# Placing the logits products of a linear-attention and mixture-of-experts kernel in pairs, at other steps of a block

### Which function is being tuned?

```python
def reference(...):
    # _attn_ref: linear attention with a decaying state, per head
    state = gamma * state + k[t] v[t]^T ;  y[t] = scale * q[t] state
    x = attn_out as rows                      # 3072 tokens x 512
    # _moe_ref
    h = x @ w_in                              # 512 -> 2048
    g = s * relu(h)**2 + b
    x2 = g @ w_out                            # 2048 -> 512
    # _moe2_ref
    logits = x2 @ w_gate                      # 8 experts, 384 tokens each, assigned greedily
    out[mask_e] = relu(x2[mask_e] @ w1[e]) @ w2[e]
```

### Which lines change?

Steps of a block at which the pieces stand:

| | before | after |
|---|---|---|
| quads 0, 1, 2 of block 0 | 4, 11, 14 | 6, 11, 14 |
| quad 3 of block 0 | 2 of block 1 | 2 of block 1 |
| quads 0, 1 of blocks 1 to 4 | 6, 10 | both at 8 |
| quads 2, 3 of blocks 1 to 4 | 14, and 2 of the next block | both at 0 of the next block |
| quads of block 5 | 0 and 1 at 8, 2 and 3 after the blocks | the same |
| logits of the block before | 6 | 8 |
| inserts of block 1 | 2, 6, 10, 14 | 2, 5, 8, 12 |
| inserts of blocks 2 to 4 | 2, 6, 10, 14 | 0, 4, 8, 12 |
| first `w_og_turn` | 3 | 4 |

The waits that guard these places move with them.

```diff
-ATT_AT = [{4: 0, 8: 1, 11: 2, 14: 3}] + [{2: 0, 6: 1, 10: 2, 14: 3}] * (N_BLK - 2) + [{}]
+ATT_AT = [{4: 0, 8: 1, 11: 2, 14: 3}, {2: 0, 5: 1, 8: 2, 12: 3}] + [{0: 0, 4: 1, 8: 2, 12: 3}] * (N_BLK - 3) + [{}]
-QUAD_AT = {6: 0, 10: 1, 14: 2}
-FIRST_QUAD_AT, LAST_QUADS_AT = {4: 0, 11: 1, 14: 2}, 8
-LAST_QUAD_AT, LOGITS_AT = 2, 6
+QUADS_AT = [{6: (0,), 11: (1,), 14: (2,)}] + [{8: (0, 1)}] * (N_BLK - 1)
+LEFT_AT = [{}, {2: (3,)}] + [{0: (2, 3)}] * (N_BLK - 2)
+LOGITS_AT = 8
-W_OG_AT = {3: 0, 8: 1, 11: 2, 14: 3}
+W_OG_AT = {4: 0, 8: 1, 11: 2, 14: 3}
...
-                    if blk and f == LAST_QUAD_AT + 1:
+                    if f - 1 in LEFT_AT[blk]:
                         partial_copy(blk - 1)
...
-                    pe.wait_ge(w_og_ready, max(n - CPB - 1, 1))
+                    if n > CPB + 1:
+                        pe.wait_ge(w_og_ready, n - CPB - 1)
...
-                pe.wait_ge(state_added, adds(CPB + 1 + c if c else CPB) + 1)
+                pe.wait_ge(state_added, adds(CPB + 1 + c) + 1)
...
-                n = (blk + 2) * CPB + 2
+                n = (blk + 2) * CPB + 3
...
-                    quads = QUAD_AT if blk else FIRST_QUAD_AT
-                    if blk < N_BLK - 1 and f in quads:
-                        quad(blk, quads[f])
-                    if blk == N_BLK - 1 and f == LAST_QUADS_AT:
-                        quad(blk, 0)
-                        quad(blk, 1)
+                    for q in LEFT_AT[blk].get(f, ()):
+                        quad(blk - 1, q)
+                    for q in QUADS_AT[blk].get(f, ()):
+                        quad(blk, q)
...
-                    if blk and f == LAST_QUAD_AT:
-                        quad(blk - 1, QUADS - 1)
                     if blk and f == LOGITS_AT:
                         logits(blk - 1)
...
-                    if blk == 0 and f == min(W_OG_AT):
-                        w_og_copy(0)
```

### What did one profiled run look like?

How to read it: one execution, slowest core, us unless ns; L and a number is a source line. 1 busy time by engine, 2 the same in 40 slices (tenths; PEclk the granted TensorE clock), 3 DMA queues, 4 the chain that set the end, 5 groups by cost and what they waited for, 6 DMA issues and landing times.

```text
span 928.3 us, 18520 instructions
## 1 busy us (share of the span) xinstructions
PE 922.3 (99%) x7449; PEld 748.4 (81%) x7449; DVE 519.1 (56%) x1218; ACT 296.3 (32%) x557; POOL 229.8 (25%) x216
## 2 busy tenths in 40 slices
PE   9999999999999999999999999999999999999998
PEld 6777777778787777777777777778999999999997
DVE  6785666565665466467676765774434434434420
ACT  3454444344443452010101010101443543544521
POOL 5232322222222000001010111001443543553521
PEclk9999999999999999999999999999999999999999
DMA  9986656666665468667675767285735635635500
GB/s 335 332 312 241 236 223 243 236 225 228 242 235 195 181 241 325 239 211 231 202 238 195 249 198 229 87 262 159 237 114 181 204 117 179 205 118 177 182 35 34
DMA packets 81317, 192.93 MB, mean 208 GB/s; under 512 B 8880, under 2 KB 17584, under 8 KB 81232
## 3 DMA queue, kind: packets, MB, share of 16 engines
q1 hardware_dynamic: 77200, 178.98, 56.5%
q0 software_dynamic: 3840, 12.59, 4.1%
q10 hardware_dynamic: 192, 0.19, 0.1%
HBM read 128.54 MB, written 63.18 MB: 207 GB/s over the span
## 4 chain that ended last, share of the span: by engine, by line
PE 96%; DVE 3%; issue 0%; POOLq 0%; POOL 0%; ACT 0%; DVEq 0%
PE bank L1084 29%; PE bank L1205 27%; PE bank L1249 14%; PE bank L1264 14%; PE bank L1009 3%; PE bank L919 1%; PE bank L878 1%; PE bank L907 1%; PE bank L1225 1%; PE bank L943 1%; PE bank L1118 1%; PE bank L883 1%; PE bank L968 0%; PE bank L979 0%; PE bank L1033 0%; DVE over L1456 0%
## 5 line engine op out<-in xcount | busy, mean ns | idle before, releaser
L1084 PE MATMUL bank<-x,wi_hi 128*128 128x512 f32 x768 | 240.5, 395 | 0.0
L1084 PEld LDWEIGHTS bank<-x,wi_hi 128*128 128x128 f32 x768 | 141.8, 188 | 44.7 <-issue 10.9
L699 POOL TENSOR_TENSOR w_lo<-w_raw,w_hi 128x512 fp32r<-128x512 f32 x72 | 93.2, 1303 | 300.4 <-ACT w_hi L817 300.2
L1084 PE MATMUL bank<-x,wi_lo 128*128 128x512 f32 x384 | 149.3, 390 | 0.0
L1205 PE MATMUL bank<-wo_b,g_back 128*128 128x512 f32 x552 | 136.9, 398 | 0.0
L1335 DVE SCALAR_TENSOR_TENSOR u_sb<-u_sb,cst 128x512 f32<-128x512 f32 x96 | 79.0, 822 | 96.0 <-ACT u_sb L744 96.0
L817 ACT ACTIVATE w_hi<-w_raw 128x512 fp32r<-128x512 f32 x128 | 76.8, 637 | 155.4 <-DMA w_raw<-in_w 154.9
L1205 PEld LDWEIGHTS bank<-wo_b,g_back 128*128 128x128 f32 x552 | 100.0, 189 | 19.2 <-issue 0.8
L744 ACT ACTIVATE u_sb<-bank 128x512 f32<-128x512 f32 x96 | 57.4, 598 | 181.4 <-PE bank L1084 179.3
L1644 DVE TENSOR_TENSOR w_lo<-w_raw,w_hi 128x512 fp32r<-128x512 f32 x56 | 59.8, 1067 | 63.7 <-ACT w_hi L817 62.6
L1639 DVE SCALAR_TENSOR_TENSOR e_lo<-bank,e_hi 128x384 fp32r<-128x384 f32 x64 | 35.4, 554 | 99.6 <-ACT e_hi L855 85.7
(11 more groups left out here) (209 smaller groups left out, 1215.9 us busy)
## 6 DMA issues: line engine op xcount, KB each, us to landing
g_rows<-g_sb SPq DMA_DIRECT2D x96, 512.0 KB, 3.0
g_back<-g_rows SPq DMA_DIRECT2D x80, 512.0 KB, 3.6
w_raw<-in_w SPq DMA_DIRECT2D x128, 256.0 KB, 3.9
x_rows<-x SPq DMA_DIRECT2D x25, 256.0 KB, 4.8
g_back<-g_rows SPq DMA_DIRECT2D x16, 384.0 KB, 4.4
kT<-in_k_turned SPq DMA_DIRECT2D x22, 256.0 KB, 4.0
qT<-in_q_turned SPq DMA_DIRECT2D x22, 256.0 KB, 4.3
vin<-in_v SPq DMA_DIRECT2D x22, 256.0 KB, 3.7
```

The costliest lines, as they stand in the source:

```text
L699: pool.tensor_tensor(low, w_raw[:, (p * E_PIECES + n) % RAW, :], high.bitcast(F32), ALU.subtract).then_inc(w1_lo_done, 1)
L1084: last = pe.matmul(up[i % 2][:, :], w[:, t, fs], x[:, half, t, :], start=(n_ == 0), stop=(n_ == len(products) - 1))
```

### What were the times without the change?

| | |
|---|---|
| time, median of 3 runs (us) | 930.91 (929.75 to 931.16) |
| the profiled execution's own time (us) | 930.14 |
| its span in the trace (us) | 928.3 |
| TensorE matmuls busy | 922.3 us, 99% |
| VectorE / ScalarE / GpSimd busy | 56% / 32% / 25% |
| chain that ended last | TensorE 96%, VectorE 3% |
| L1084 (first products) in the chain | 29% |
| L1009 (`quad`) in the chain | 3% |
| granted TensorE clock | full in all 40 slices |

### Faster or slower?

The kernel needs nearly the same time, 0.19% less.

The changed kernel takes 928.41 us (median, 927.78 to 930.71) against 930.33 us (929.43 to 931.41) of the kernel before, timed beside it. The ratio is 0.9981, with a 95% interval of 0.9974 to 0.9987, so the gain is 1.2 to 2.4 us. The profiled execution took 928.14 us with a span of 926.3 us, 2.0 us less than before. The granted clock stayed full.

What follows compares the result with a forecast made beforehand. TensorE's own time was taken to bound the six blocks; pairs in blocks 1 to 4 (1.15 us), block 0 (0.14 and 0.19) and the last block (0.19 and 0.09) gave about 1.75 us, so 929.2 us, range 928.2 to 930.6.

Steps and rivals of the forecast that it cites:

- the eight pairs: Blocks 1 to 4: two new pairs of quads each, 8 in all, were to save 1.15 us.
- The regrouping of block 0: Block 0: first quad beside `w_og_parts` at step 6 saves 0.14 us, one interruption less saves 0.19 us.
- the last block: Last block: logits join the quads at 8, saving 0.19 us for an interruption and 0.09 us in the logits.
- TensorE's own time is all that counts: Six blocks: TensorE is the limit, its pieces follow without a gap; no product is removed, only passes and grouping change.
- The price of a pairing: Quads: one alone took 1.00 us, two in a row 1.85 us, so a pairing saves about 0.14 to 0.15 us.
- The price of an interruption: First products: a step alone took 2.95 us, two in a row 5.71 us, so one interruption less saves 0.19 us.
- 0.09 us for the logits: Last block: logits behind a quad took 0.28 us against 0.37 us alone, saving 0.09 us.
- moved inserts give nothing: Blocks 1 to 4: they keep their four or five interruptions, so inserts moved there give nothing.
- pairs only pay in company: Six blocks: pairings and interruptions were priced separately; blocks 1 to 4 were to keep their four or five interruptions.
- The held relu: Steps 0 and 8: relu waits for a later quad, expected hidden, as TensorE needs it two steps on.
- The strongest way to the other side: Held relu delays ScalarE and VectorE; nine places wait some 0.4 us each, about 933 us; slower by over 0.2%: 0.09.
- the 5.0 us: Six blocks: TensorE's weight loads waited for the relu only 5.0 us in the whole stretch, supporting TensorE as the limit.

### Why was the prediction right?

The forecast was 929.2 us, a gain of 1.7 us; measured were 1.9 us in the median and 1.97 us in the trace of the first products, between the first increment and the end of the last step. In absolute terms 928.41 us lies 0.8 us under the forecast, but 0.6 us of that is the starting point: the forecast began at 930.91 us, and the kernel before, timed beside the change, took 930.33 us.

**The main cause.** TensorE executes the same matmuls in fewer and larger groups. Putting the logits products of blocks 1 to 4 by twos gave 1.31 us (with the eight pairs taken apart again, and all else left, that stretch grew by 1.31 us). The regrouping of block 0 gave 0.32 us (put back alone: 0.32 us). The 0.34 us that remain of the 1.97 us are the last block's, where the logits joined the quads of step 8. That part was not put back alone in this block only, but with the logits put alone at step 6 in five blocks the stretch grew by 1.60 us, 0.32 us each, and by 0.36 us in the last block itself. Why a larger group costs TensorE less than two small ones the traces do not show; they show how much.

**That TensorE's own time is all that counts.** Right. The chain through the blocks is TensorE's piece by piece, but for 0.04 us at one insert, before and after, and no time saved in it was lost to a wait. The kernel gained 2.0 us over its whole span, so nothing downstream took it back.

**The price of a pairing, 0.14 to 0.15 us.** Slightly low; it was 0.16 us. Lone and paired quads in the chain (1.00 and 1.85 us) gave the quads' own share, 0.15 us. What they leave out is that the first products behind a lone quad are 0.04 us longer than behind an insert, and behind a pair 0.01 us (11.15, 11.11 and 11.12 us for four steps).

**The price of an interruption, 0.19 us, and 0.09 us for the logits.** The first was low. I took it from two steps apart (2.95 us each) against two in one piece (5.71 us), but that piece stood behind a quad; behind other work it takes 5.67 us. Eight more breaks, seven by a pair of quads and one by the logits, cost the first products 2.02 us, 0.25 us each (0.28 us by a pair at the place read closely: 5.68 and 5.71 us against 11.11), and five breaks by the small logits alone 0.22 us each. So the last block came out at 0.34 us and not 0.28. Where the inserts and logits were put back in their old places with the quads still paired, that error and logits that I had left out gave 2.67 us more where I expected 1.5 to 2.0.

**That moved inserts give nothing.** Right. With the inserts in their new places and the quads lone, a middle block takes 56.89 us, to the hundredth what it took before; with the quads in pairs it takes 56.55 us.

**That pairs only pay in company.** The prediction counted breaks as well as pairs, and this is what decides. With the inserts at their old steps and the quads still paired at steps of their own, the kernel took 931.05 us, no better than before (ratio 1.0006, 0.9997 to 1.0015). The pairs' gain is there and eaten by the breaks.

**The held relu.** The strongest way to the other side was that ScalarE waits at steps 0 and 8 until a quad frees its slot, and that this makes TensorE wait. ScalarE's wait is there, nine times and 36.7 us in all, and TensorE has none: its program asks for that relu two steps later, and the chain shows no piece of ScalarE and no gap behind the nine places. With 13.7 us of the wait taken away (quads ahead of the inserts) the first products took 262.28 us against 262.38. That kernel was 1.01 us longer for other reasons, of which 0.71 us, at one insert, stay unexplained.

**A row read wrongly, without harm.** I read the 5.0 us that the weight loads of the first products waited "for relu" as waits for ScalarE. They are not. Those gaps are 0.8 us each and stand behind quads and parts products, plain fp32 products with 512 columns: the load of the next weights began when the quad was over, with the quads lone, for instance, at 204.46 us behind a quad that began at 203.47 us. The same gap is put down to "issue" at one place and to the relu at another (0.84 us both). Both labels together make 19 gaps before and 9 after, exactly the number of places where first products stand right behind such a group, while ScalarE's waits for quads grew from 1 to 9. By the Trainium skill ("TensorE: Matmul & The Clock Gate", Part 3, "The mechanism"), weight loads overlap with matmuls in flight only when they go to other row groups, though the same section also lets a load go ahead when it goes to a background weight buffer. These traces agree with the first for the change from quads to first products, where both sets of weights fill 128 rows and the load waited the quad out. They don't show it as a rule: within the first products, also 128 rows each time, the loads take 188 ns each while a step of 12 matmuls takes 2.72 us, 0.23 us a matmul, so load and matmul must overlap there.

### What carries over to other kernels?

Where one engine sets the time, count how often it passes between kinds of work, and price a pass from the chain: the same steps in one piece against two. Putting small pieces together paid here only where each group took a place that was interrupted anyhow; the same pairs at places of their own were worth nothing. And a releaser named beside an idle gap is a guess: look whether the gap's length follows the work ahead of it or the engine that is named.

### What did the runs show of the hardware that I had not expected?

- The price of a pass depends on what stands ahead. Behind quads the next four steps took 11.12 us (a pair) to 11.15 us (a lone quad), behind an insert 11.11 us, and a step that follows a break takes 2.95 us against 2.72 us within a piece.
- Small products cost more in one company than in another. The turning or the logits take 0.28 us behind a quad and 0.37 us behind an insert or alone; one small product that sums the bias, whose weights are 128 wide, took 0.12 us between first products and 0.33 us behind a quad. I have no measured cause for these differences.
- A quad is four plain fp32 products, 32 columns of weights and 512 moving columns each, and eight instructions in the trace. Within a pair its weight loads came in waves of four, 0.43 us apart, at the full granted clock: two waves, 0.86 us, for a whole quad.
